# An RWKV layer, a gated mixture and a channel mix on one core: a new order in the first half, other banks and another order for the softmax

### Which function is being tuned?

```python
# r, k, v, w: (4, 8, 768, 48); u: (8, 48)
for t in range(S):                                   # first layer, S = 768
    cur = einsum('bhd,bhe->bhde', u * kt, vt)
    y[:, :, t] = einsum('bhd,bhde->bhe', rt, state + cur)
    state = wt[..., None] * state + einsum('bhd,bhe->bhde', kt, vt)
x = y.transpose(0, 2, 1, 3).reshape(B, S, 384)
...
logits = x @ w_gate                                  # second layer, 4 experts of width 64
for e in range(4):                                   # weight: softmax over the two best logits
    a = softmax(causal(scale * (x @ wq[e]) @ (x @ wk[e]).T))
    out += weight_e * (a @ (x @ wv[e]) @ wo[e])
...
xk, xr = mu * x + (1 - mu) * x_prev                  # third layer, one mu for each
out = sigmoid(xr @ w_r) * (max(xk @ w_k, 0) ** 2 @ w_v)   # w_k: 384 x 1024
```

### What does the change do?

- The part of the transposes: in the halves h > 0, part k = 0, 1, 2 goes to bank 4 + k, so a third part goes to bank 6, which is also the bank of the attention's output; before, the parts alternated between banks 4 and 5. In the first half, parts go to banks 7 and 5 and the output to bank 4; before, all of them used bank 7.
- In each attention step VectorE scales the probabilities of the step before ahead of this step's maxima.
- The product that makes `carry` moves from VectorE to GpSimd in all chunks, and the two reciprocals each raise the semaphore.
- The loads of w are split from those of r and k, and the loads of the first three chunks and of the attention's weights have a new order.
- The lists of all four compute engines for the first half have a new order. ScalarE gets one more small activation, with a scale from a tensor, ahead of its first work.

```diff
@@ -229,13 +229,19 @@
...
         def _(sp):
-            def load_rkw(n):
+            def load_w(n):
+                b, c = divmod(n, NC)
+                if b > 0:
+                    sp.wait_ge(y_psum, n - NC + 1)
+                    if c < NC - 1:
+                        sp.wait_ge(upd_psum, updates_until(n - NC) + 1)
+                sp.dma_start(w_sb[:, c, :], wT[b, :, c, :]).then_inc(w_loaded[c], 16)
+            def load_r_k(n):
...
                 tok = slice(c * P, (c + 1) * P)
-                if b > 0:
-                    sp.wait_ge(y_psum, n - NC + 1)
-                sp.dma_start(w_sb[:, c, :], wT[b, :, c, :]).then_inc(w_loaded[c], 16)
                 for t, src in ((r_sb, rT), (k_sb, kT)):
...
@@ -260,20 +266,24 @@
...
-            load_rkw(0)
+            load_w(0)
             sp.dma_start(u_sb[:, :], u).then_inc(L_U, 16)
             load_rk(0)
-            load_rkw(1)
+            load_w(1)
+            load_r_k(0)
+            load_r_k(1)
+            load_rk(1)
+            load_w(2)
             load_v(0)
-            load_rk(1)
+            load_r_k(2)
+            load_rk(2)
             load_v(1)
-            load_rkw(2)
-            load_rk(2)
-            load_v(2)
             sp.dma_start(wqk_sb[:, :, :], wqk).then_inc(L_QK, 16)
             sp.dma_start(wvg_sb[:, :, :], wvg).then_inc(L_VG, 16)
+            load_v(2)
             for n in range(HC, NC):
-                load_rkw(n)
+                load_w(n)
+                load_r_k(n)
                 if n == HC:
...
@@ -291,7 +301,8 @@
...
                     for j in range(HC):
-                        load_rkw(HC * (h + 2) + j)
+                        load_w(HC * (h + 2) + j)
+                        load_r_k(HC * (h + 2) + j)
                     for j in range(HC):
...
@@ -333,13 +344,21 @@
...
+            def carry_product(n):
+                c = n % NC
+                if c > 0:
+                    pool.wait_ge(decay_done, n + 1)
+                    g.tensor_tensor(carry[:, :, c - 1], dec[:, (n - 1) % 2, 1, :, HALF], dec[:, n % 2, 0, :, HALF],
+                                    ALU.mult).then_inc(carry_ready, 1)
             def decayed(n):
...
                 iback, ion = idec[:, n % 2, 0, :, :], idec[:, n % 2, 1, :, :]
-                pool.wait_ge(idecay_ready, n + 1)
+                pool.wait_ge(idecay_ready, 2 * n + 2)
                 pool.wait_ge(rkw_loaded[c], 32 * (n // NC + 1))
...
@@ -356,39 +375,49 @@
...
-            for n in range(2):
-                products(n)
-                decayed(n)
+            products(0)
+            decayed(0)
+            products(1)
+            carry_product(1)
+            decayed(1)
             products(2)
             carried(0)
+            carry_product(2)
             decayed(2)
             carried(1)
+            carry_product(3)
             products(3)
+            carry_product(4)
             decayed(3)
-            carried(2)
             products(4)
             decayed(4)
+            products(5)
+            carry_product(5)
+            decayed(5)
+            carried(2)
             carried(3)
-            products(5)
-            decayed(5)
             carried(4)
...
                 products(n)
+                carry_product(n)
                 decayed(n)
...
                     products(n0 + 3)
+                    carry_product(n0 + 3)
                     decayed(n0 + 3)
...
                     products(n0 + 4)
+                    carry_product(n0 + 4)
                     decayed(n0 + 4)
...
                     products(n0 + 5)
+                    carry_product(n0 + 5)
                     decayed(n0 + 5)
...
@@ -428,12 +457,12 @@
...
                         act.wait_ge(oT_psum, h * STEPS + m)
-                    a.copy(probT[:, j * P:(j + nj) * P], bank[:, 7 if h == 0 else 4 + K % 2, 0:nj * P]).then_inc(pt_ready, 1)
+                    a.copy(probT[:, j * P:(j + nj) * P], bank[:, (7, 5)[k] if h == 0 else 4 + k, 0:nj * P]).then_inc(pt_ready, 1)
             def first_output(m):
                 act.wait_ge(oT_psum, m + 1)
-                a.copy(oT_sb[:, m % QM, (m // QM) * P:(m // QM + 1) * P], bank[:, 7, 0:P]).then_inc(oT_ready, 1)
+                a.copy(oT_sb[:, m % QM, (m // QM) * P:(m // QM + 1) * P], bank[:, 4, 0:P]).then_inc(oT_ready, 1)
             def attention_step(h, i, fill):
...
@@ -525,6 +554,7 @@
...
             act.wait_ge(const_ready, 1)
+            a.activation(rsum[:, 0:1], ident[:, 0:1], ACT.Copy, scale=ident[:, 0:1])
             diagonal(0)
...
@@ -533,33 +563,33 @@
...
             x_chunk(1)
-            keys_by_token(2)
-            diagonal(3)
             first_projections(1)
             x_chunk(2)
-            keys_by_token(3)
+            diagonal(3)
+            first_projections(2)
+            keys_by_token(2)
             diagonal(4)
-            first_projections(2)
             gate_exponentials(0)
             exponentials(0, 0)
-            x_chunk(3)
-            keys_by_token(4)
+            keys_by_token(3)
             exponentials(0, 1)
             transposed(0, 0)
+            keys_by_token(4)
             exponentials(0, 2)
+            transposed(0, 1)
             first_output(0)
             diagonal(5)
-            transposed(0, 1)
             exponentials(0, 3)
+            transposed(0, 2)
             first_output(1)
+            x_chunk(3)
+            exponentials(0, 4)
+            transposed(0, 3)
+            first_output(2)
             x_chunk(4)
-            transposed(0, 2)
-            exponentials(0, 4)
-            first_output(2)
-            transposed(0, 3)
             exponentials(0, 5)
+            transposed(0, 4)
             first_output(3)
-            transposed(0, 4)
             x_chunk(5)
...
@@ -601,33 +631,33 @@
...
-            def decay(n, step):
+            def scan(n):
                 c = n % NC
-                if step == 0:
-                    dve.wait_ge(w_loaded[c], 16 * (n // NC + 1))
-                    if n >= 2:
-                        dve.wait_ge(hats_ready, n - 1)
-                        dve.wait_ge(idecay_ready, n)
-                    d.tensor_tensor_scan(dec[:, n % 2, :, :, :].rearrange("p h a x -> p (h a x)"), w_sb[:, c, :], begin[:, :],
-                                         0.0, ALU.mult, ALU.add).then_inc(decay_done, 1)
-                elif step == 1:
-                    dve.wait_ge(decay_done, n + 1)
-                    if c > 0:
-                        if n >= NC:
-                            dve.wait_ge(state_ready, updates_until(n - NC))
-                        d.tensor_tensor(carry[:, :, c - 1], dec[:, (n - 1) % 2, 1, :, HALF], dec[:, n % 2, 0, :, HALF],
-                                        ALU.mult).then_inc(carry_ready, 1)
-                    d.reciprocal(idec[:, n % 2, 0, :, :], dec[:, n % 2, 0, :, :])
-                elif step == 2:
-                    d.reciprocal(idec[:, n % 2, 1, :, :], dec[:, n % 2, 1, :, :]).then_inc(idecay_ready, 1)
-                else:
-                    dve.wait_ge(rku_ready, n + 1)
-                    if n >= NC:
-                        dve.wait_ge(diag_ready, n - NC + 1)
-                    d.tensor_reduce(bonus[:, c, :], rk_sb[:, n % RK_SLOTS, 0, :].rearrange("p (h d) -> p h d", d=D),
-                                    axis=AX.X, op=ALU.add).then_inc(bonus_ready, 1)
+                dve.wait_ge(w_loaded[c], 16 * (n // NC + 1))
+                if n >= 2:
+                    dve.wait_ge(hats_ready, n - 1)
+                    dve.wait_ge(idecay_ready, 2 * n - 2)
+                    dve.wait_ge(carry_ready, carries_until(n))
+                d.tensor_tensor_scan(dec[:, n % 2, :, :, :].rearrange("p h a x -> p (h a x)"), w_sb[:, c, :], begin[:, :],
+                                     0.0, ALU.mult, ALU.add).then_inc(decay_done, 1)
+            def inverse(n, half):
+                dve.wait_ge(decay_done, n + 1)
+                if n >= 2:
+                    dve.wait_ge(hats_ready, n - 1)
+                d.reciprocal(idec[:, n % 2, half, :, :], dec[:, n % 2, half, :, :]).then_inc(idecay_ready, 1)
+            def bonuses(n):
+                c = n % NC
+                dve.wait_ge(rku_ready, n + 1)
+                if n >= NC:
+                    dve.wait_ge(diag_ready, n - NC + 1)
+                d.tensor_reduce(bonus[:, c, :], rk_sb[:, n % RK_SLOTS, 0, :].rearrange("p (h d) -> p h d", d=D),
+                                axis=AX.X, op=ALU.add).then_inc(bonus_ready, 1)
             def mix(hh, q):
@@ -664,10 +694,10 @@
...
             def attention_step(h, i):
+                if 1 <= i <= STEPS:
+                    scale(h, i - 1)
                 if i < STEPS:
                     maxima(h, i)
-                if 1 <= i <= STEPS:
-                    scale(h, i - 1)
                 if 2 <= i < STEPS + 2:
...
@@ -776,39 +806,56 @@
...
             def whole_decay(n):
-                for step in range(4):
-                    decay(n, step)
```

(129 more changed lines are left out.)

### What did one profiled run look like?

One profiled execution on the slowest core, in us unless ns is written; L12 is line 12 of the kernel. 1 busy time (PEld: TensorE's weight loads), 2 busy tenths in 40 slices (PEclk: granted clock), 3 DMA queues, 4 the chain that ended last, 5 costly groups with the idle time before them and its releaser, 6 DMA issues.

```text
span 728.1 us, 12345 instructions
## 1 busy us (share of the span) xinstructions
PE 693.2 (95%) x4864; PEld 448.3 (62%) x4864; DVE 388.2 (53%) x773; ACT 321.7 (44%) x804; POOL 147.5 (20%) x179
## 2 busy tenths in 40 slices
PE   6996899999999999999999999999999999999998
PEld 6974555566656665566656665566665666555554
DVE  6997875365753846529364747445574323542200
ACT  2554446551465135662345424555146613554330
POOL 6763510034101601015110431003510000000000
PEclk9998999999999999999999999999999999999999
DMA  9996400002600070000710035000000000000000
GB/s 240 299 329 183 145 3 2 1 1 75 182 2 1 23 233 1 2 1 12 205 41 1 1 103 154 1 0 2 33 1 1 0 24 12 1 1 0 33 0 33
DMA packets 36921, 43.36 MB, mean 60 GB/s; under 512 B 2560, under 2 KB 27264, under 8 KB 36608
## 3 DMA queue, kind: packets, MB, share of 16 engines
q1 hardware_dynamic: 36864, 42.57, 19.8%
HBM read 37.84 MB, written 4.72 MB: 58 GB/s over the span
## 4 chain that ended last, share of the span: by engine, by line
PE 85%; DVE 6%; ACT 4%; issue 3%; DMA 1%; SPq 0%; DVEq 0%; ACTq 0%
PE bank L876 75%; PE bank L880 5%; PE bank L1037 3%; PE bank L1033 2%; ACT shared L431 2%; DVE idec L622 1%; DVE dec L613 1%; ACT k_sb L413 1%; DVE nmax L649 1%; DMA w_sb<-in_wT 1%; DVE att L682 1%; DVE shared L662 1%; DVE carry L620 1%; DVE idec L624 0%; DVE state L703 0%
## 5 line engine op out<-in xcount | busy, mean ns | idle before, releaser
L876 PE MATMUL bank<-wv_sb,k_sb 128*128 128x384 f32 x384 | 139.4, 497 | 0.0
L876 PE MATMUL bank<-xk_sb,wk_sb 128*128 128x384 f32 x384 | 138.1, 499 | 0.0
L649 DVE TENSOR_REDUCE nmax<-bank 128x1 f32<-128x128 f32 (+5 forms) x96 | 55.5, 620 | 92.2 <-PE bank L876 92.1
L876 PEld LDWEIGHTS bank<-xk_sb,wk_sb 128*128 128x128 f32 x384 | 68.4, 190 | 42.9 <-issue 5.5
L876 PEld LDWEIGHTS bank<-wv_sb,k_sb 128*128 128x128 f32 x384 | 67.5, 190 | 38.8 <-issue 3.7
L422 ACT ACTIVATE shared<-bank,nmax 128x128 f32<-128x128 f32 (+5 forms) x96 | 59.9, 629 | 52.4 <-DVE nmax L649 52.4
L357 POOL TENSOR_TENSOR state<-state,carry 112x512 f32<-112x512 f32 x20 | 24.8, 1238 | 263.4 <-DVE state L701 147.5
L880 PE MATMUL bank<-ident,shared 128*128 128x128 f32 x336 | 49.8, 280 | 20.9 <-ACT shared L431 10.3
L880 PEld LDWEIGHTS bank<-ident,shared 128*128 128x128 f32 x336 | 37.6, 141 | 43.7 <-ACT shared L431 14.6
L876 PE MATMUL bank<-xT_sb,wqk_sb 128*128 128x384 f32 (+1 forms) x240 | 63.9, 423 | 0.0
L452 ACT ACTIVATE att<-ident,bonus 128x128 f32<-128x128 f32 x192 | 58.7, 392 | 7.2 <-DVE bonus L629 7.2
(11 more groups left out here) (91 smaller groups left out, 989.5 us busy)
## 6 DMA issues: line engine op xcount, KB each, us to landing
rk_sb<-in_rk SPq DMA_DIRECT2D x24, 384.0 KB, 7.1
v_sb<-in_v SPq DMA_DIRECT2D x24, 256.0 KB, 7.5
w_sb<-in_wT SPq DMA_DIRECT2D x24, 227.5 KB, 5.5
r_sb<-in_rT SPq DMA_DIRECT2D x24, 224.0 KB, 5.1
k_sb<-in_kT SPq DMA_DIRECT2D x24, 224.0 KB, 6.5
out<-out_sb SPq DMA_DIRECT2D x24, 192.0 KB, 1.9
wk_sb<-in_w_k SPq DMA_DIRECT2D x1, 1536.0 KB, 12.0
wv_sb<-in_w_v SPq DMA_DIRECT2D x1, 1536.0 KB, 16.6
```

Of the source, the lines that this page charges most:

```text
L649: d.tensor_reduce(nmax[:, n:n + 1], scores(h, i, e)[:, 0:w], axis=AX.X, op=ALU.max, negate=True).then_inc(max_ready, 1)
L876: return nc.tensor.matmul(out, lhsT, rhs, start=start, stop=stop)
```

### What were the times without the change?

| | before |
|---|---|
| median of 3 runs | 732.02 us (731.32 to 732.1) |
| the profiled execution's own time | 729.87 us |
| its span | 728.1 us |
| TensorE (PE) busy | 693.2 us, 95% |
| VectorE (DVE) busy | 388.2 us, 53% |
| ScalarE (ACT) busy | 321.7 us, 44% |
| GpSimd (POOL) busy | 147.5 us, 20% |
| mean granted clock of TensorE | 0.993 |

### What was predicted before the run?

The prediction took TensorE to bound the kernel from the second half on and VectorE its first 50 us; gains of 10.5 + 3 + 3 = 16.5 us gave 715.5 us, range 708 to 723 us.

### Did it help?

New time over old: 0.9693, so faster.

| | before | after |
|---|---|---|
| median of 4 runs | 731.7 us | 709.03 us (708.54 to 709.19) |
| the profiled execution's own time | 729.87 us | 708.54 us |
| its span | 728.1 us | 706.8 us |
| TensorE busy | 693.2 us, 95% | 685.7 us, 97% |
| VectorE busy | 388.2 us | 385.2 us |

The kernel became faster by 22.7 us (731.7 - 709.03): ratio 0.9693, 95% interval 0.9674 to 0.9711. The prediction had said 715.5 us. The two traced executions are 21.3 us apart.

What follows compares the result with a forecast made beforehand.

Steps and rivals of the forecast that it cites:

- the two waits of 9.0 and 2.9 us: Later halves: 16 transpose waits for ScalarE's copy, 9.0 us, and four for scaling, 2.9 us; 10.5 us of gain taken.
- handovers that might stay: Later halves: some handover may stay, so of minus 9.0 and minus 2.9 us only 10.5 us was taken.
- VectorE bounds the first 50 us: First half: five carry products, 4.1 us, leave VectorE and the attention's first maxima come earlier; 3 us of gain.
- The shared bank: First half, up to its output projection: transposes wait for one bank; about five steps lose some 0.6 us each, 3 us.
- a chain over maxima and exponentials: First half's attention: the chain from scores over maxima and exponentials stays, so about five steps give some 0.6 us each.
- Scaling first delays the exponentials: Rival, 42 later steps: exponentials 0.6 us later, TensorE's scores wait, 25 us lost against 16.5 won, 740 us; slower 0.05.

### Why was the prediction right, and which of its parts were wrong?

The forecast was 715.5 us, with 708 to 723 us as its range; measured was 709.03 us, from 731.7 us. So the way and the range were right, the range by 1 us only: 16.5 us of gain were forecast and 22.7 us came. The main cause is that TensorE no longer waits in the middle of its transposes. With only the two edits of the later halves (third part of the transposes in the output's PSUM bank, scaling ahead of maxima) the kernel took 715.12 us, and with only the new banks of the first half 723.34 us, where the kernel before took 732.5 us. These gains, 17.4 and 9.2 us by the medians, add up to more than the 22.7 us; the kernel before itself varied from 728.9 to 735.4 us beside these runs. The traces are split at the first output projection, the matmuls that end the first half's attention: there the two gains are 15.7 us behind it and 6.6 us ahead of it, where the whole change shows 15.2 and 6.1 us.

**"In the later halves TensorE sets the time, and the two waits of 9.0 and 2.9 us lie on its path": right, and sized too low, 10.5 us for 15.2 us in the trace.** The forecast even took off 1.4 us for handovers that might stay. None stayed. The missing term is what a wait costs beside its idle time. With the old wait put back and the new bank kept, the kernel took 722.57 us instead of 709.03 us: 12.6 us of idle time, and 3.1 us more busy time for the same 312 transposes, so each of 16 breaks costs some 0.19 us. At the end of the first half, six transposes in one group take 0.88 us, and in two groups of four and two 0.63 + 0.44 = 1.07 us. The Trainium skill, in "TensorE: Matmul & The Clock Gate", section "Step-by-step: what each phase is for", says that the drain of one matmul overlaps the fill of the next, while an isolated one can't hide its drain. This trace agrees: an unbroken group of transposes has no such loss. Against this term runs a new wait of 2.1 us in all, before the state update. The forecast missed it. Of the 15.2 us, 9.4 us is idle time and 5.8 us busy time; 4.4 us of the latter is in the transposes, and the other 1.4 us was not separated by a run.

**"VectorE bounds the first 50 us, and taking 4.1 us of carry products off it, with earlier maxima, gives 3 us": wrong in that an earlier start of the attention was taken for an earlier end.** A row of instructions with little idle time before them was read as a bound on the end of the half. VectorE may well have bounded the start: in the new order the attention's first scores start 5.5 us earlier (41.84 us instead of 47.30 us). But the first output projection starts at 76.0 us, and at 75.6 us with the banks alone in the old order. With the carry product back on VectorE in the new order the kernel took 709.7 us, the same; moving it alone in the old order was not tried. The masks, state sums and the recurrence of the fourth chunk were only moved into the attention, so what the new order gains at its start is lost in it. Behind waits of 1.54 and 0.74 us, the last of which ends at 48.29 us, TensorE's granted clock is low too. The windows of the kernel after give the length, then busy time and instructions of TensorE, its weight loads, VectorE, ScalarE and GpSimd, then the granted clock:

```profile
48.00:54.00 6.00, 3.98 (x16) 2.65 (x16) 5.66 (x18) 1.61 (x6) 3.12 (x5) 0.50 1.16 245
54.00:60.00 6.00, 6.00 (x84) 4.22 (x84) 4.19 (x12) 2.78 (x11) 1.05 (x1) 0.66 1.04 323
```

0.50 is 1.2 GHz. How much of the 5.5 us goes to the clock and how much to the moved work was not separated.

**"The shared bank costs five steps of the first half some 0.6 us each, 3 us": the right cause, sized at a third to a half.** The banks alone, in the old order, gave 9.2 us by the medians (ratio 0.9888, 0.9856 to 0.9921), and 6.6 us by the start of the first output projection in the traces (82.2 and 75.6 us). The forecast read two waits of 1.47 us and one of 0.68 us and cut them down, because a chain over maxima and exponentials would take up what is freed. TensorE's waits ahead of transposes were 8.8 us in all, the longest 2.8 us. The chain did take up a part, but TensorE's idle time from 38 us to that projection still fell by 4.4 us, and its busy time by 2.2 us, a term that the forecast did not have. The busy time went with the clock: in the kernel before it was at a mean of 0.7 for 12 us, falling in the wait of 2.8 us, and a group of eight matmuls took 0.65 us instead of 0.40 us; in the trace with the banks alone it stayed at 1.00 from 48 to 72 us. That was not so in every execution: another trace with the same banks and order had a clock of 0.50 from 62.5 to 68 us, behind a wait of 2.43 us.

So in the first half two wrong terms cancelled, which is luck: 3 + 3 us forecast, 6.1 us in the trace, and the banks alone account for all of it. Its new order, the order of the loads (710.3 us with the old one, inside the interval), the moved carry product (709.7 us without) and the extra activation (708.57 us without) show no gain that could be measured. With the old order of the first half, the banks, the two edits of the later halves, and ScalarE's diagonal matrices made earlier so that they don't hold up the state update, the kernel took 701.93 us, ratio 0.96 to the kernel before; the new order with the same edits had 0.9598.

**"Scaling first delays the exponentials, 740 us": did not happen.** Scaling ahead of the maxima alone took 727.92 us, ratio 0.9943. Before, VectorE sat idle ahead of the maxima, waiting for the scores, 3.57 us in this step, so the scaling of the step before, 1.6 us, fits in there:

```profile
125.88 1.82 DVE L649 TENSOR_REDUCE nmax<-bank 128x1 f32<-128x768 f32 x2 [3.57 <-PE bank L876]
```

### What carries over to other kernels?

Where TensorE sets the time, price a wait in the middle of its work as its idle time plus the break (here some 0.2 us each), look in more than one trace whether the clock is lower behind it, and look first for a PSUM bank that makes it unnecessary. An engine whose list runs without gaps is not yet the bound of a stage's end: take a few microseconds off it and see. When several edits change one stage, time each alone: here one edit of a few lines, the banks, had the whole gain of the first half. When a wait is removed, list the waits of the same engine again, since here the next one, behind ScalarE's order, was worth another 5 to 6 us for a few moved lines.

### What did the runs show of the hardware that was not expected?

- A break in a row of 128 x 128 transposes in float32 costs TensorE about 0.19 us of busy time beside the wait (44.0 us against 40.9 us over 16 breaks).
- The same product of 112 x 4 elements took VectorE 0.16 to 0.17 us where GpSimd was idle beside it (9 of 20 in the kernel before), and 0.46 to 0.83 us where GpSimd was in an instruction of its own (the other 11). Its duration doesn't follow the loads: at 164.5 us, with no transfer running and GpSimd busy, it took 0.78 us; at 189.0 us, with a DMA share of 1.27 and GpSimd idle, 0.16 us. GpSimd took 0.21 us for it (median of 20, after). So by these rows most of the 4.1 us that the five products took up to 56 us went with GpSimd's work beside them: at 0.16 us each they would be 0.8 us (an estimate).
- In the kernel before TensorE's granted clock fell in a wait of 2.80 us, to 0.50 (1.2 GHz) from 58 to 62 us, with a mean of 0.73 and 0.70 from 54 to 66 us. In the changed kernel it was 0.50 from 48 to 54 us, behind waits of 1.54 and 0.74 us. With the new banks in the old order the same wait of 2.4 us was followed by 1.00 in one execution and by 0.50 in another: one trace does not show what a wait does to the clock.
